# A delta-rule recurrence in four quarters of TensorE's array, with the orders of five engines redrawn

**Trace summary.** How to read it: one execution, slowest core, us unless ns; L and a number is a source line. 1 busy time by engine, 2 the same in 40 slices (tenths; PEclk the granted TensorE clock), 3 DMA queues, 4 the chain that set the end, 5 groups by cost and what they waited for, 6 DMA issues and landing times.

```text
span 1404.9 us, 34313 instructions
## 1 busy us (share of the span) xinstructions
PE 1344.5 (96%) x12765; PEld 1234.7 (88%) x12766; DVE 1017.4 (72%) x1936; ACT 368.6 (26%) x883; POOL 379.0 (27%) x460
## 2 busy tenths in 40 slices
PE   7889899889999999999999999999999999999996
PEld 7779788888899899987999999999999999999996
DVE  5678787656656666678877777777777777777775
ACT  3557677530111111122121111111121111211110
POOL 1001011115444440575122221213131313131325
PEclk8999999989999999999999999999999999999998
DMA  6655454445333321100000000000000000000003
GB/s 156 134 113 135 107 139 109 121 138 183 111 121 107 108 74 63 41 12 12 23 12 22 11 22 11 23 11 22 11 22 11 22 11 22 11 22 12 11 18 117
DMA packets 101968, 85.55 MB, mean 61 GB/s; under 512 B 57521, under 2 KB 93489, under 8 KB 101873
## 3 DMA queue, kind: packets, MB, share of 16 engines
q1 hardware_dynamic: 78336, 44.62, 12.7%
q10 hardware_dynamic: 20464, 29.89, 6.7%
q0 software_dynamic: 3072, 9.71, 1.9%
HBM read 68.01 MB, written 16.18 MB: 60 GB/s over the span
## 4 chain that ended last, share of the span: by engine, by line
PE 88%; DVE 4%; issue 3%; ACT 2%; POOL 1%; DMA 1%; SPq 0%; ACTq 0%; POOLq 0%; DVEq 0%
PE bank L1022 23%; PE bank L1024 23%; PE bank L1023 23%; PE bank L785 12%; PE bank L1058 2%; PE bank L908 1%; PE bank L911 1%; ACT R L1229 1%; POOL out_dram L779 1%; PE bank L1029 1%; PE bank L919 1%; DVE sums L1909 1%; DVE x_mixed L1896 0%; DMA kt_sb<-in_kt_dram 0%; ACTq L1237 0%
## 5 line engine op out<-in xcount | busy, mean ns | idle before, releaser
L1924 DVE SCALAR_TENSOR_TENSOR y_all<-bank,aux_all,y_all 128x384 f32<-128x384 f32 x360 | 218.0, 616 | 102.4 <-PE bank L1024 100.1
L1464 ACT ACTIVATE gTh<-sums 128x512 fp32r<-128x512 f32 x192 | 110.9, 624 | 614.3 <-PE bank L1024 610.5
L1909 DVE TENSOR_TENSOR sums<-bank,sums 128x512 f32<-128x512 f32 x336 | 223.7, 688 | 59.2 <-PE bank L1024 45.8
L1022 PE MATMUL bank<-v2h,gTh 128*128 128x384 f32 x768 | 257.2, 335 | 1.4 <-DVE y_all L1924 0.7
L1024 PE MATMUL bank<-v2h,gTl 128*128 128x384 f32 x768 | 257.2, 335 | 0.0
L1023 PE MATMUL bank<-v2l,gTh 128*128 128x384 f32 x768 | 256.9, 334 | 0.0
L662 POOL TENSOR_TENSOR w_split_sb<-w_raw,w_split_sb 128x384 fp32r<-128x384 f32 (+1 forms) x98 | 110.3, 1170 | 156.4 <-ACT w_split_sb L1418 142.3
L1022 PEld LDWEIGHTS bank<-v2h,gTh 128*128 128x128 f32 x768 | 144.2, 188 | 3.9 <-DVE y_all L1924 1.0
L1023 PEld LDWEIGHTS bank<-v2l,gTh 128*128 128x128 f32 x768 | 144.2, 188 | 1.8
L1024 PEld LDWEIGHTS bank<-v2h,gTl 128*128 128x128 f32 x768 | 144.1, 188 | 0.0
L1913 DVE SCALAR_TENSOR_TENSOR gTl<-sums,gTh 128x512 fp32r<-128x512 f32 x192 | 139.4, 767 | 4.9 <-ACT gTh L1464 1.6
(11 more groups left out here) (239 smaller groups left out, 2668.0 us busy)
## 6 DMA issues: line engine op xcount, KB each, us to landing
w_raw<-in_moe_w_dram ACTq DMA_DIRECT2D x13, 1536.0 KB, 6.9
xs_in<-x_rows SPq DMA_DIRECT2D x31, 203.0 KB, 2.4
v_raw<-in_moe_w_dram SPq DMA_DIRECT2D x15, 384.0 KB, 3.1
kq_sb<-in_kq_dram SPq DMA_DIRECT2D x28, 192.0 KB, 3.7
vt_sb<-in_vt_dram ACTq DMA_DIRECT2D x20, 192.0 KB
vA_raw<-in_moe_w_dram SPq DMA_DIRECT2D x15, 256.0 KB, 2.6
kq_sb<-in_kq_dram SPq DMA_DIRECT2D x14, 256.0 KB, 6.0
x_rows<-zeros SPq DMA_DIRECT2D x15, 203.0 KB, 4.0
```

Source lines behind the costliest of these rows:

```text
L1022: pe.matmul(dst, lh, rh, start=first, stop=False)
L1464: act.activation(sum_place(gTh, k), sums[:, SUM_TILE[k]], ACT.Relu).then_inc(g_hi, 1)
L1909: dve.tensor_tensor(out_, x, y, ALU.add).then_inc(sum_ok, 1)
L1924: dve.scalar_tensor_tensor(out=a, in0=src, scalar=share, in1=a, op0=ALU.mult, op1=ALU.add).then_inc(acc_ok, 1)
```

**Timings so far.**

| what | value |
|---|---|
| median of 3 runs | 1403.96 us (1402.88 to 1404.4) |
| span of the profiled execution | 1404.9 us |
| TensorE matmul busy | 1344.5 us (96%) |
| VectorE busy | 1017.4 us (72%) |
| ScalarE busy | 368.6 us (26%) |
| GpSimd busy | 379.0 us (27%) |
| mean granted TensorE clock | 0.985 |
| share of the chain that ended last | PE 88%, DVE 4%, issue 3%, ACT 2% |

**Computes.**

```python
k_n = k / (np.linalg.norm(k, axis=-1, keepdims=True) + 1e-06)
for t in range(S):
    kt, vt, bt = (k_n[:, :, t], v[:, :, t], beta[:, :, t, None])
    y[:, :, t] = np.einsum('bhd,bhde->bhe', q[:, :, t], state)
    v_old = np.einsum('bhde,bhd->bhe', state, kt)
    state = state + bt[:, :, :, None] * np.einsum('bhd,bhe->bhde', kt, vt - v_old)
...
mask = e_idx == e
h = np.maximum(x[mask] @ w1[e], 0.0)
out[mask] = gate_w[mask, None] * eom[mask, e, None] * (h @ w2[e])
...
out += p[:, e:e + 1] * (np.maximum(x @ w1[e], 0.0) @ w2[e])
```

**Patch.** The first chunk keeps the old order. The keys and queries lie on the other half of the partitions, and so does the state, so that five kinds of product read one half and write the other; the products with Y, delta and PT keep reading and writing the same half. From the second chunk on, heads of two products alternate in four blocks. The gram and query products of the same heads share a bank, two banks in all where there were two before. GpSimd takes the clearing of Y and of the sums from ScalarE, and the products of the key lengths from VectorE, which keeps the sum and the reciprocals. SyncE, ScalarE and VectorE get new orders.

```diff
+        def gram_bank(n, p):
+            return bank[3] if n == 0 and p == 1 else bank[0] if n < 3 else bank[p]
+        def query_bank(n, p):
+            return bank[1] if n < 3 else bank[p]
...
+            def inverse_cleared(c):
+                pool.wait_ge(f_mm, 2 * c + 2)
+                pool.memset(Y[:, c % NY], 0.0).then_inc(y_clear, 1)
+            def sums_cleared(c):
+                for t in range(3 * (c - 1), min(3 * c, NT + 1)):
+                    pool.memset(y_all[:, t], 0.0).then_inc(y_zero, 1)
+            def roots_floored(n):
...
+            def lengths_refined(n):
...
+            def gains_taken(n):
...
             for c in range(NC):
+                if c + 4 < NC:
+                    roots_floored(c + 4)
+                if c + NY < NC:
+                    inverse_cleared(c)
+                if c + 4 < NC:
+                    lengths_refined(c + 4)
+                if c + 4 < NC:
+                    gains_taken(c + 4)
+                if c >= 1:
+                    sums_cleared(c)
+                if c >= 1:
+                    rows_out(c - 1)
...
+            def keys(n, a, which, h):
+                return kq_sb[half_rows(CH - a, key_rows(n)), n % NKQ, which, h]
+            def gram_head(n, h):
+                for a in HALVES:
+                    k = keys(n, a, 0, h)
+                    last = mul(gram_bank(n, h // NH)[half_rows(a), CH * (h % NH):CH * (h % NH) + CH], k, k)
...
+            def predict_head(c, h):
+                for a in HALVES:
+                    last = mul(small(3 + h // NH, a, h), keys(c, a, 0, h), columns(state[:, c % 2], CH - a, h))
+            def advance_head(c, h):
+                for a in HALVES:
+                    last = mul(small(3 + h // NH, CH - a, h), kt_sb[half_rows(a), c % NKT, D * h:D * h + CH], columns(delta, a, h))
+            def solve_head(c, h):
+                for a in HALVES:
+                    e = columns(vt_sb[:, 0] if c == 0 else err, a, h)
+                    last = mul(small(3 + h // NH, a, h), Y[half_rows(a), c % NY, h], e)
...
+            def solve0_with_predict1(c):
+                solve_ready(c, 0)
+                if c >= 1:
+                    pe.wait_ge(s_ok, 2 * c + 1 - 1)
+                for i in range(NH):
+                    a = solve_head(c, NH * 0 + i)
                     if c >= 1:
+                        b = predict_head(c, NH * 1 + i)
...
+            def advance0_with_solve1(c):
...
+                for i in range(NH):
+                    if c + 1 < NC:
+                        a = advance_head(c, NH * 0 + i)
+                    b = solve_head(c, NH * 1 + i)
...
+            def delta0_with_state1(c):
...
+            def query1_with_right16(c):
...
+            for c in range(1, NC):
+                predict0(c)
+                gates_turned(c - 1)
+                gram0(c)
+                solve0_with_predict1(c)
+                gram1(c)
                 if c >= 2:
                     ranks(c - 2, 7, 320)
+                state0(c)
+                advance0_with_solve1(c)
+                delta0_with_state1(c)
+                left16(c)
+                gates_product(c - 1)
+                query0(c)
+                query1_with_right16(c)
+                delta1(c)
+                gates_back(c - 1)
...
+                left32(c)
+                advance1(c)
+                right32(c)
...
+            for c in range(1, NC):
                 if c >= 1:
                     error_taken(c, 0)
...
+                if c + 2 < NC:
                     for i in range(1, 6):
                         substitute(c + 2, i)
+                delta_taken(c, 0)
+                if c >= 1:
+                    error_taken(c, 1)
+                if c + 2 < NC:
+                    for i in range(6, HB):
+                        substitute(c + 2, i)
...
+                if c + 1 < NC:
+                    blocks_turned(c + 1)
+                if c + 2 < NC:
+                    join_left(c + 2)
+                delta_taken(c, 1)
+                if c + 2 < NC:
+                    join_right(c + 2)
+                if c + 1 < NC:
+                    level16_taken(c + 1)
+                if c + 4 < NC:
+                    squares_summed(c + 4)
+                if c + 3 < NC:
+                    query_masked(c + 3, 0)
+                    query_masked(c + 3, 1)
+                if c + 4 < NC:
+                    floors_inverted(c + 4)
+                if c + 1 < NC:
+                    state_taken(c, 0)
+                    state_taken(c, 1)
+                    level32_taken(c + 1)
                 if c + 4 < NC:
+                    lengths_inverted(c + 4)
...
-        'kq': _np.concatenate([by_dim(k), by_dim(q)], axis=2),
+        'kq': _np.concatenate([by_dim(k), by_dim(q)], axis=2)[:, ::-1],
```

More of the change, by code:

```diff
@@ L544, in _ @@
             load_vt(1, 1)
-            for c in range(NC):
+            blocks_written(3, 0, NU)
+            blocks_out(3)
+            sp.wait_ge(read_mm, 2)
+            inverse_written(2)
+            load_q(4, 0)
+            load_q(4, 1)
+            blocks_in(2)
+            for c in range(1, NC - 3):
+                if c + 4 < NC:
+                    load_k(c + 4, 0)
+                blocks_written(c + 3, 0, NU)
+                inverse_written(c + 2)
+                if c == 2:
+                    sp.wait_ge(cleared, 2)
+                front_rows(c - 2)
+                if c == 1:
+                    load_padding()
+                if c + 4 < NC:
+                    load_k(c + 4, 1)
+                if c + 4 < NC:
+                    load_q(c + 4, 0)
+                blocks_out(c + 3)
+                if c + 4 < NC:
+                    load_q(c + 4, 1)
+                blocks_in(c + 2)
+            for c in range(NC - 3, NC):
                 if c == NC - 1:
@@ L663, in low_part @@
                 last.then_inc(lo_ok, 1)
+            def inverse_cleared(c):
[5 more added lines that the diff above has]
+            def roots_floored(n):
+                pool.wait_ge(root_ok, n + 1)
+                pool.tensor_scalar(norms[:, 2, :], norms[:, 1, :], 1e-30, None, ALU.max).then_inc(floor_ok, 1)
+            def lengths_refined(n):
+                ss, rt, a, b = (norms[:, i, :] for i in range(4))
+                pool.wait_ge(floor_inverse, n - 3)
+                pool.tensor_tensor(a, ss, b, ALU.mult).then_inc(length_link, 1)
+                pool.wait_ge(length_link, 2 * (n - 4) + 1)
+                pool.tensor_tensor(b, rt, a, ALU.add).then_inc(length_link, 1)
+                pool.wait_ge(length_link, 2 * (n - 4) + 2)
+                pool.tensor_scalar(length[:, n, :], b, 0.5, 1e-6, ALU.mult, ALU.add).then_inc(length_ok, 1)
+            def gains_taken(n):
+                a, r = norms[:, 2, :], norms[:, 4, :]
+                pool.wait_ge(length_inverse, n - 3)
+                pool.tensor_tensor(a, beta_sb[:, n, :], r, ALU.mult).then_inc(gain_link, 1)
+                pool.wait_ge(gain_link, 2 * (n - 4) + 1)
+                pool.tensor_tensor(gain[:, n, :], a, r, ALU.mult).then_inc(gain_link, 1)
+                pool.wait_ge(gain_link, 2 * (n - 4) + 2)
+                pool.tensor_scalar(minus_gain[:, n, :], gain[:, n, :], -1.0, None, ALU.mult).then_inc(gain_ok, 1)
             pool.wait_ge(cleared, 2)
@@ L835, in level16_left, with left16_heads, right16_heads, left32_heads @@
                     pe.wait_ge(y32_ok, n)
+            def left16_heads(g):
+                for a in HALVES:
+                    last = mul(level_out(a, g), R16[half_rows(a), g], X16[half_rows(a), g])
+                return last
+            def right16_heads(n, g):
+                for a in HALVES:
+                    last = mul(level_out(a, g), Z16[half_rows(a), g], solved16(Y[half_rows(a), n % NY], g))
+                return last
+            def left32_heads(g):
+                for a in HALVES:
+                    last = mul(level_out(a, g), R32[half_rows(a), g], X32[half_rows(a), g])
+                return last
+            def right32_heads(n, g):
+                for a in HALVES:
+                    last = mul(level_out(a, g), Z32[half_rows(a), g], solved32(Y[half_rows(a), n % NY])[:, g])
+                return last
+            def level16_left(n):
+                left16_ready(n)
                 for g in range(NG):
-                    for a in HALVES:
-                        last = mul(level_out(a, g), R16[half_rows(a), g], X16[half_rows(a), g])
+                    last = left16_heads(g)
                 last.then_inc(z16_mm, 1)
@@ L858, in level32_right @@
                 for g in range(NG):
[L859 to L860 removed]
+                    last = right32_heads(n, g)
                 last.then_inc(y32_mm, 1)
@@ L871, in columns, with solve_ready @@
                 return tile[half_rows(a)].rearrange("p h d -> p (h d)")[:, D * h:D * h + wide(h)]
[L873 to L880, removed]
+            def predict_head(c, h):
+                for a in HALVES:
```

(274 more changed lines are left out.)

139 lines of the change are left out of this document (79 added, 60 removed).

**After the run.** Change in run time: -0.7%.

The changed kernel takes 1394.89 us (median of 4 runs, 1393.26 to 1396.75) against 1403.42 us before: a ratio of 0.993 with a 95% interval of 0.9904 to 0.9955. It is faster by 8.5 us, where 28 us were forecast.

A forecast was written before the change was run, and what follows sets the result against it. TensorE's order and rate were taken to set each chunk of the recurrence. Quarter overlap saves 2.5 us a chunk, 28 us over eleven chunks, with later stages unchanged: 1404 - 28 = 1376 us, range 1356 to 1402.

The forecast's parts named there:

- The quarters overlap: TensorE's 64 head products, 8.2 us a chunk: full overlap of the quarters would save 4.1 us; 60%, 2.5 us, was taken.
- Its order and rate set the chunk: Recurrence: TensorE, busy 18.1 us of a chunk of about 20.0 and nearly without a gap, sets the chunk's length.
- Some of the gain back as waits for VectorE: Recurrence: VectorE, 15.8 us busy, must carry a chunk of some 17.5 us in its new order; no separate size given.
- 0.91 us as the longest: TensorE's list in a chunk: the longest gap is the 0.91 us before the level product.
- GpSimd's share is off the path: Clearing leaving ScalarE (about 1.05 us and 3 x 0.52 us) and small products leaving VectorE do not set the chunk.
- way to the other side: Recurrence: quarters do not overlap, TensorE waits for VectorE and GpSimd; 1 us a chunk gives 1415 us; slower had 0.14.
- The chunk of 20.0 us: Recurrence: from the second chunk on, one chunk was read from the profile as about 20.0 us.

**Why the prediction was wrong.**

The direction was right, the size was not: 1376 us was forecast (1356 to 1402), and 1394.89 us measured. The time lies inside the range, but the gain of 8.5 us is less than a third of the 28 us forecast, and it comes from another part of the change.

- **The quarters overlap: right, and more than assumed.** The forecast let 60% of the full overlap come, 2.5 us a chunk. A block in which products on all four quarters alternate takes 1.06 us for 76 matmul records, where a block on two quarters took 2.02, and TensorE's busy time fell by 2.9 us a chunk.
- **"Its order and rate set the chunk", so that less busy time is less time: this step failed.** Something else keeps TensorE's pace: its instructions arrive in packets of 16 KB, in the recurrence one for each 256 matmul and weight-load records. In an added stretch of 384 products without any wait, four quarters worked 2.10 us on such a packet and stood still for 1.38 to 1.66 us, so that a packet lasted 3.48 to 3.76 us; two quarters needed 3.77 us for it and had no gap. So the blocks of 64x64 products on two quarters ran at the pace of the supply already, and what the quarters save in a block turned into waiting: in seven chunks TensorE's busy time fell by 20.5 us and its gaps for instructions rose from 3.0 to 18.0 us. With all products back on two quarters and the rest of the change kept, the kernel took 1396.07 us, the same as with four.
- **The pace of instructions is the cause, not a symptom.** For a test four of the kinds of product took four heads at once, the same columns in 23% fewer instructions (three of the four heads' outputs are then not theirs, so such a kernel serves for its time alone). With that the changed kernel took 1368.93 us, and with two quarters besides 1385.16 us. So the quarters are worth 16 us once the instructions suffice, and 1 us as the kernel stands. On the kernel before the same edit gave 11 us, so 15 of the 26 us that it gave the changed one come from the stalls that it removes.
- **The clock is part of what the stalls cost, and no run separates it.** The granted clock over seven chunks was 0.96 in the changed kernel, 0.99 before and with two quarters, and 1.00 with fewer instructions. At 0.96 of 145 us TensorE loses up to 5.8 us; that is an estimate from these two numbers, and one of the three falls stands behind a wait for the inverse's blocks and not for instructions.
- **"Some of the gain back as waits for VectorE": wrong in sign.** The sum had no term for the new orders, and the text beside it expected a cost from them. They, with the alternating of products and the banks that belong to them, are what brought the measured 8.5 us: with two quarters in the new orders the ratio to the kernel before is 0.9944, with four 0.993. The forecast had taken TensorE to be nearly without gaps, with 0.91 us as the longest; but from 70 to 300 us the old order had six such gaps ahead of the first level products, 9.9 us in all and up to 2.89 us long, and these could be saved. What in the orders does it was read from the traces and not isolated by a run: the level products need the inverse's blocks, which travel through DRAM, and before, VectorE met them at their landing in seven chunks. These are VectorE's waits from 70 to 280 us, first before, then in the new orders on two quarters (us in total, times, longest):

```profile
DVE X L1582 <- DMA Y<-inverse_blocks: 14.3, 7, 3.4
```

```profile
DVE X L1885 <- DMA Y<-inverse_blocks: 4.7, 2, 3.0
```

  With them TensorE's 9.9 us of gaps shrank to 0.4 us in one place. By the diff, VectorE now finishes the substitution earlier in its chunk and takes up the blocks of the chunk before behind it, so that in most chunks they have landed when they are wanted.
- **GpSimd's share is off the path: right.** With the clearing back on ScalarE and the small products back on VectorE the kernel took 1394.97 us.
- **The forecast's way to the other side had half of the truth.** It said that instructions may come no faster than in the profile before. They did not, but it tied that to quarters that do not overlap and to waits for VectorE and GpSimd; the quarters overlapped, and TensorE then stood still between packets.
- **The chunk of 20.0 us was misread.** Two of the three stretches behind it were cuts of 20 us and not chunks; the mean chunk was 21.35 us. The sum did not use this number.

The main cause of the measured outcome: the new orders save about 8 us, and the four quarters, at 1.2 us within the spread, add almost nothing, since TensorE's instructions arrive no faster than one packet of 256 records in 3.5 to 3.8 us, the pace that blocks on two quarters already had.

What stays open: how much of the 8 us is owed to which engine's order, to the alternating of products or to the banks; what four quarters would bring in the old orders; how much the clock cost; and why a packet is not requested earlier.

**What to carry to other kernels.**

A list of many small products in straight-line code has a second limit beside the array: the instructions themselves. Before small products are made to overlap, count the matmul and weight-load records of each block and set them against the time in which 256 of them arrive. The average over a chunk hides it: it was 4.5 us for 256 records here, while packets came every 3.5 to 3.8 us where TensorE did nothing but small products. If a block already works at that pace, save instructions first, and only then use more quarters. One stationary tile against more moving columns saves them where products share that tile; in this kernel the heads do not, and the test that did it gave up right outputs. A gap in the middle of a block that waits for nothing, and that comes back every so many records, is the mark of it in a timeline.

Before calling an engine free of gaps, look at several periods of its list, cut at the same event each time.

**What the runs showed of the hardware.**

- TensorE's instructions are brought by DMA while the kernel runs: 67 packets of 16 KB in 1394.9 us, and 58 where the recurrence had 23% fewer instructions a chunk. In the five gaps of the changed kernel that were read one by one, TensorE goes on 1.3 to 1.5 us after the end of a packet's transfer.
- In the stretch without waits the packets came one by one: each started 1.1 to 1.6 us after TensorE went on behind the packet before, and the transfer itself took 0.9 to 1.4 of the 3.5 to 3.8 us.
- All four 64x64 quarters of the array work at once, at 1.8 times the pace of two between the stalls: 128 matmuls in 2.10 us against 3.77 us on the two diagonal quarters. With the stalls it is 1.2 times, 18.74 against 22.61 us for 768 matmuls.
- With fewer instructions on four quarters VectorE becomes the busiest engine of the recurrence: 109.6 us in the 120.5 us of seven chunks, beside TensorE's 106.4. That it sets the chunk there was not tested.
